# Attention and two expert layers on one core: transposes of the probabilities ahead of the scores, value products a group later

### Which function is being tuned?

```python
def attention(q, k, v):                 # (2, 8, 768, 64) each
    k_sum = k.reshape(B, H, nb, 32, D).max(axis=3)
    v_sum = v.reshape(B, H, nb, 32, D).mean(axis=3)
    near = where(|i - j| < 16, scale * q @ k.T, -1e9)        # 768 x 768
    far = scale * q @ k_sum.T + log(32)                      # 768 x 24
    a = softmax(concat([near, far]))
    return a @ concat([v, v_sum])
x = attention(q, k, v) as (1536, 512)
x = (silu(x @ w_gate) * (x @ w_val)) @ w_out                 # d_ff 1536
h = x @ w_in                                                 # d_ff 2048
return ((a0 + a1*h + a2*h^2 + a3*h^3) / (1 + |b0*h| + |b1|*h^2 + 1e-6)) @ w2_out
```

### What does the change do?

The scores of a group run three groups ahead instead of two, behind the transposes of the probabilities of the current group and those of the tiles; the value product of the group before is last in the step. `pT` has two places. A second output bank serves groups 17 and 19. The masks are written as quadrants of 64 x 64, each in its own part of the array, and the logarithm of the block size is added to the summaries' columns in four further products. The first weights come in parts of 256, 512 and 768 columns, the first two behind other windows of values; the first gate block is cut in quarters over four steps; the first gate and value products stand a step earlier. Tiles of k and the last of q are turned a step earlier in part. The diff, cut:

```diff
         split_nat = [place.rearrange("p h r d -> p (h r d)").rearrange("p (r h d) -> p r h d", r=2, h=H)
                      for place in nat]
         probs = carve(3 * HP * KEYS).rearrange("p (s h c) -> p s h c", s=3, h=HP)
-        pT = sb("pT", [P, HP, P])
+        pT = sb("pT", [P, 2, HP, P])
         assert used[0] <= KT * F2
...
               w1o_raw[:, 0:HP * S].rearrange("p (h s) -> p h s", h=HP)]
         ident = sb("ident", [P, P])
-        pick = sb("pick", [P, P], BF16)
+        pick = sb("pick", [P, TQ], BF16)
+        ones = sb("ones", [P, TQ], BF16)
+        logs = sb("logs", [P, NS], BF16)
         masks = sb("masks", [P, 3, KEYS], BF16)
         avg = sb("avg", [P, NTILE, NS])
         bias = sb("bias", [P, 3, HP])
...
         pT_bank = psum[:, 7, :].rearrange("p (h c) -> p h c", h=HP)
+        def o_bank_number(g):
+
+            return 5 if g % 2 and min(TWO_OUTPUTS) <= g <= max(TWO_OUTPUTS) else 6
+
         def o_bank(g):
-            return psum[:, 6, 0:HP * TQ].rearrange("p (h c) -> p h c", h=HP)
+            return psum[:, o_bank_number(g), 0:HP * TQ].rearrange("p (h c) -> p h c", h=HP)
         def vs_part(n, j):
             return psum[32 * j:32 * j + NS, bank_number(n), j * P:(j + 1) * P]
...
             return psum[:, 4 + m % 2, :]
-        W_PARTS = 3
+        W_PARTS = [(0, 2 * P), (2 * P, F1 // 2), (F1 // 2, F1)]
         W1O_PARTS = [(0, 2), (2, 4), (4, FT1)]
-        FP = F1 // W_PARTS
-        assert FP % (2 * P) == 0
+        assert all(lo % (2 * P) == 0 for lo, _ in W_PARTS)
         ident_ready = sem("ident_ready")
         idle_ready = sem("idle_ready")
         win_ready = sem("win_ready")
...
         N1 = NBLK * FT1
         N2 = NBLK * FT2
         LAG = 3
-        K_STEPS = [3, 4, 5, 6, 7, 8]
-        Q_STEPS = {2: (1, 2), 3: (6, 8), 4: (9, 10), 5: (15, 16)}
-
-        WEIGHTS_BEHIND = [13, 15, 18, 20]
+        Q_LAST = 15
+        K_STEPS = [3, 4, 5, 5, 6, 7]
+        AHEAD = 3
+        TWO_OUTPUTS = range(Q_LAST + 2, N_G - 4)
+        Q_STEPS = {2: (1, 2), 3: (6, 8), 4: (9, 10), 5: (Q_LAST - 1, Q_LAST)}
+
+        WEIGHTS_BEHIND = [14, 15, 21, 23]
         FIRST_TURNS = [("k", n) for n in range(NTILE)] + [("q", 0)]
         START = FIRST_TURNS + [("v", n) for n in range(NTILE)]
...
                     found.append(halves("q", n)[steps.index(g)])
             if b + 1 < B:
-                if i in K_STEPS:
-                    m = K_STEPS.index(i)
-                    found.append(("k", b + 1, m // 2, m % 2))
+                found += [("k", b + 1, *divmod(m, 2)) for m, step in enumerate(K_STEPS) if step == i]
                 if i == NG - 1:
                     found += [x for n in range(NTILE - 1) for x in halves("v", (b + 1) * NTILE + n)]
             if b > 0 and i == 0:
...
                          w_in[:, u, LO].rearrange("p (m c) -> p m c", m=2 * KT)],
                         gv_raw[:, :, ds(j * (2 * P) + u * P, P)], b * FT1 + j * 2 + u, w_in_hi, w_in_lo)
+            def first_low(i):
+                if i < KT - 1:
+                    pool.wait_ge(first_hi, i + 1)
+                else:
+                    pool.wait_ge(w_in_hi, 1)
+                ms = slice(2 * i, 2 * i + 2)
+                nc.gpsimd.tensor_tensor(w_in[:, 0, LO].rearrange("p (m c) -> p m c", m=2 * KT)[:, ms],
+                                        gv_raw[:, ms, 0:P],
+                                        w_in[:, 0, HI].rearrange("p (m c) -> p m c", m=2 * KT)[:, ms].bitcast(F32),
+                                        ALU.subtract).then_inc(w_in_lo if i == KT - 1 else first_lo, 1)
+
             def spread_value_sums(g):
                 pool.wait_ge(vsum_copied, HP * (g // NG + 1))
                 if g >= VS:
...
                 if 0 < g % NG < VS:
                     spread_value_sums(g)
-                if N_G - 3 <= g < N_G - 1:
-                    cut_low1(0, 0, g - (N_G - 3))
+                if N_G - 7 <= g < N_G - 3:
+                    first_low(g - (N_G - 7))
+                if g == N_G - 2:
+                    cut_low1(0, 0, 1)
             def cut_low1_out(b, j, u):
                 cut_low([w_o[:, u, HI], w_o[:, u, LO]],
...
                 nc.scalar.copy(w_in[:, u, HI].rearrange("p (m c) -> p m c", m=2 * KT),
                                gv_raw[:, :, ds(j * (2 * P) + u * P, P)]).then_inc(w_in_hi, 1)
+            def first_high(i):
+
+                if i == 0:
+                    act.wait_ge(w1_in[0], 32)
+                    act.wait_ge(w_in_free, 1)
+                ms = slice(2 * i, 2 * i + 2)
+                nc.scalar.copy(w_in[:, 0, HI].rearrange("p (m c) -> p m c", m=2 * KT)[:, ms],
+                               gv_raw[:, ms, 0:P]).then_inc(w_in_hi if i == KT - 1 else first_hi, 1)
+
             def exponentials(g):
                 act.wait_ge(bias_ready, g + 1)
                 if g >= 3:
...
             take_halves(-1)
             exponentials(0)
             exponentials(1)
+            take_halves(0)
             for g in range(N_G):
+                if g + 2 < N_G:
+                    exponentials(g + 2)
+                if g >= 1:
+                    take_halves(g)
+                if g == N_G - 2:
+                    silu_gate(0, 0, 0)
                 if g >= 1:
                     high_x(g - 1)
-                take_halves(g)
-                if g + 2 < N_G:
-                    exponentials(g + 2)
-
-                if g == N_G - 5:
-                    act.wait_ge(w1_in[0], 32)
-                    cut_high1(0, 0, 0)
-                if g == N_G - 4:
+
+                if N_G - 8 <= g < N_G - 4:
+                    first_high(g - (N_G - 8))
+                if g == N_G - 3:
                     cut_high1(0, 0, 1)
-                if g == N_G - 2:
-                    silu_gate(0, 0, 0)
             high_x(N_G - 1)
             def cut_high1_out(b, j, u):
...
             def copy_pT(g):
                 dve.wait_ge(pT_ready, g + 1)
-                if g >= 1:
-                    dve.wait_ge(o_ready, g)
-                nc.vector.tensor_copy(pT[0:KEYS], pT_bank[0:KEYS]).then_inc(pT_copied, 1)
+                if g >= 2:
+                    dve.wait_ge(o_ready, g - 1)
+                nc.vector.tensor_copy(pT[0:KEYS, g % 2], pT_bank[0:KEYS]).then_inc(pT_copied, 1)
             def low_x(g):
                 dve.wait_ge(xh_copied, g + 1)
...
             max_and_bias(1)
             invert_total(0)
             copy_value_sums(0)
+            max_and_bias(2)
+            invert_total(1)
             for g in range(N_G):
+                copy_pT(g)
+                if g >= 2:
+                    low_x(g - 2)
+                if g + AHEAD < N_G:
+                    max_and_bias(g + AHEAD)
                 if g + 2 < N_G:
-                    max_and_bias(g + 2)
-                if g + 1 < N_G:
-                    invert_total(g + 1)
-                if g >= 1:
-                    low_x(g - 1)
+                    invert_total(g + 2)
                 if g > 0 and g % NG == 0:
                     copy_value_sums(g)
-                copy_pT(g)
                 take_keys(g)
+            low_x(N_G - 2)
             hidden1(0, 0, 0)
             low_x(N_G - 1)
...
                     pe.wait_ge(exp_ready, HP * (g - 1))
                 banks = score_banks(g)
                 kind = 0 if i == 0 else 2 if i == NG - 1 else 1
-                for a in range(2):
-                    mm(banks[:, a, :, 0:KEYS], pick[:],
-                       masks[:, kind, :].unsqueeze(1).to_broadcast([P, HP // 2, KEYS]), start=True, stop=False)
+                tiles = [(slice(a * D, (a + 1) * D), slice(c * TQ, (c + 1) * TQ), a)
+                         for a, c in ((0, 0), (1, 1), (0, 1), (1, 0))]
+                for side, to, a in tiles:
+                    mm(banks[to, a, :, 0:KEYS], pick[side],
+                       masks[side, kind, :].unsqueeze(1).to_broadcast([D, HP // 2, KEYS]), start=True, stop=False)
+                for side, to, a in tiles:
+                    mm(banks[to, a, :, TK:KEYS], ones[side],
+                       logs[side].unsqueeze(1).to_broadcast([D, HP // 2, NS]), start=False, stop=False)
                 at = slice(g % GT * TQ, (g % GT + 1) * TQ)
                 for j in range(HP // 2):
                     for a, c in ((0, 0), (1, 1), (0, 1), (1, 0)):
...
                     pe.wait_ge(vsum_copied, HP * (g // NG + 1))
                 elif g % NG < VS:
                     pe.wait_ge(vsum_spread, (VS - 1) * (g // NG) + g % NG)
-                if g >= 1:
-                    pe.wait_ge(xl_ready, g)
+                before = max((e for e in range(g) if o_bank_number(e) == o_bank_number(g)), default=None)
+                if before is not None:
+                    pe.wait_ge(xl_ready, before + 1)
                 for h in range(HP):
                     for a in range(2):
                         c = (2 * h + a) * D
                         row = h // (HP // 2) * TQ
```

(70 more changed lines are left out.)

### What does the profiler show before the change?

One profiled execution on the slowest core, in us unless ns is written; L12 is line 12 of the kernel. 1 busy time (PEld: TensorE's weight loads), 2 busy tenths in 40 slices (PEclk: granted clock), 3 DMA queues, 4 the chain that ended last, 5 costly groups with the idle time before them and its releaser, 6 DMA issues.

```text
span 642.2 us, 9976 instructions
## 1 busy us (share of the span) xinstructions
PE 628.7 (98%) x3574; PEld 511.6 (80%) x3575; DVE 387.2 (60%) x600; ACT 353.9 (55%) x716; POOL 360.5 (56%) x296
## 2 busy tenths in 40 slices
PE   8998899999999999999999999999999999999998
PEld 5776678888888888888888887888888888888886
DVE  4787843222242222242222259999989888888886
ACT  5886832222232222232222268887787777887775
POOL 3646644444444444444444447777767777677763
PEclk9999999999999999999999999999999999999999
DMA  9999996000000000000000060000010000000001
GB/s 250 210 206 249 242 352 268 0 1 0 0 1 0 0 0 0 0 0 0 0 0 0 2 227 0 2 1 1 1 66 2 0 1 1 34 33 0 1 1 67
DMA packets 56180, 35.60 MB, mean 55 GB/s; under 512 B 38224, under 2 KB 47440, under 8 KB 55632
## 3 DMA queue, kind: packets, MB, share of 16 engines
q1 hardware_dynamic: 56144, 35.13, 19.1%
HBM read 31.98 MB, written 3.15 MB: 55 GB/s over the span
## 4 chain that ended last, share of the span: by engine, by line
PE 87%; DVE 6%; DMA 3%; ACT 1%; POOL 1%; issue 1%; SPq 0%; DVEq 0%; POOLq 0%; ACTq 0%
PE psum L1065 16%; PE psum L1067 16%; PE psum L1066 16%; PE psum L1143 6%; PE psum L1145 6%; PE psum L1144 6%; PE psum L1040 5%; PE psum L1039 5%; PE psum L1038 5%; DMA arena<-in_q 2%; PE psum L1026 2%; PE psum L980 1%; DMA arena<-in_k 1%; PE psum L1001 1%; DVE raw L759 1%
## 5 line engine op out<-in xcount | busy, mean ns | idle before, releaser
L1065 PE MATMUL psum<-xh,w_in 128*128 128x512 f32 (+1 forms) x480 | 187.4, 390 | 0.8 <-POOL w_in L465 0.8
L1066 PE MATMUL psum<-xl,w_in 128*128 128x512 f32 (+1 forms) x480 | 186.8, 389 | 0.0
L1067 PE MATMUL psum<-xh,w_in 128*128 128x512 f32 (+1 forms) x480 | 186.8, 389 | 0.0
L465 POOL TENSOR_TENSOR w_o<-raw,w_o 128x512 fp32r<-128x512 f32 x84 | 109.0, 1298 | 117.4 <-ACT w_o L610 84.7
L826 DVE TENSOR_TENSOR arena<-psum,arena 128x512 f32<-128x512 f32 x36 | 24.9, 691 | 189.8 <-PE psum L1067 189.8
L465 POOL TENSOR_TENSOR w_in<-raw,w_in 128x1024 fp32r<-128x1024 f32 x36 | 86.3, 2397 | 71.8 <-ACT w_in L571 71.8
L1065 PEld LDWEIGHTS psum<-xh,w_in 128*128 128x128 f32 x480 | 90.1, 188 | 20.4 <-POOL w_in L465 1.2
L1067 PEld LDWEIGHTS psum<-xh,w_in 128*128 128x128 f32 x480 | 90.1, 188 | 18.8
L1066 PEld LDWEIGHTS psum<-xl,w_in 128*128 128x128 f32 x480 | 90.1, 188 | 18.7
L610 ACT CAST w_o<-raw 128x512 fp32r (+1 forms) x36 | 22.4, 625 | 125.8 <-PE psum L1040 125.8
L528 POOL TENSOR_TENSOR arena<-arena 128x512 f32<-128x512 f32 x48 | 62.3, 1298 | 43.7 <-ACT arena L683 43.7
(11 more groups left out here) (82 smaller groups left out, 1000.8 us busy)
## 6 DMA issues: line engine op xcount, KB each, us to landing
arena<-in_v SPq DMA_DIRECT2D x24, 192.0 KB, 5.1
arena<-in_moe_w_in SPq DMA_DIRECT2D x1, 4096.0 KB, 17.1
raw<-in_moe_w_gate SPq DMA_DIRECT2D x3, 1024.0 KB, 7.0
raw<-in_moe_w_val SPq DMA_DIRECT2D x3, 1024.0 KB, 8.5
raw<-in_moe_w_out SPq DMA_DIRECT2D x1, 3072.0 KB, 10.9
out<-raw SPq DMA_DIRECT2D x12, 256.0 KB, 2.2
arena<-in_k SPq DMA_DIRECT2D x4, 512.0 KB, 6.0
raw<-in_moe_w_out SPq DMA_DIRECT2D x4, 512.0 KB, 6.3
```

What stands on the lines that cost most here:

```text
L465: nc.gpsimd.tensor_tensor(dst[LO], src, dst[HI].bitcast(F32), ALU.subtract).then_inc(lo_done, 1)
L1065: mm(bank, wh, xh[:, m, tok], start=(m == 0), stop=False)
L1066: mm(bank, wh, xl[:, m, tok], start=False, stop=False)
L1067: last = mm(bank, wl, xh[:, m, tok], start=False, stop=(m == KT - 1))
```

### How long did it take before?

| | us |
|---|---|
| median of 3 runs (643.61 to 646.91) | 643.89 |
| the profiled execution | 644.27 |
| its span | 642.2 |
| TensorE busy in the span | 628.7 |
| TensorE busy in 0 to 20 | 17.01 |
| in 20 to 30, 30 to 40, 40 to 50 | 9.46, 9.02, 9.59 |
| in 50 to 60, 60 to 70, 70 to 80 | 8.81, 8.02, 8.59 |
| in 80 to 120 | 39.70 |
| in 120 to 300 | 180.00 |

### Faster or slower?

Run time went up by 0.79%.

| | before | after |
|---|---|---|
| median, us (7 runs each) | 643.69 | 649.25 |
| range of the runs, us | 643.25 to 646.91 | 647.05 to 649.87 |
| the profiled execution, us | 644.27 | 649.62 |
| its span, us | 642.2 | 647.8 |
| its mean granted clock | 1.00 | 0.994 |

The ratio is 1.0079, with a 95% interval of 1.0063 to 1.0095: slower by 0.8%, where the forecast was 0.6% faster. The time lies outside the range.

The account below looks back on a forecast made before the run. TensorE, 98% busy, was taken as the bound, so only its attention-stage idle and busy time counted: 643.9 - 3.1 (copy wait) - 1.5 (masks) = 639.3, with 0.9 given back 640.2 us; range 636.8 to 644.2.

Parts of the forecast that it names:

- with two copies the 0.68 us copy leaves this ring: Late attention groups: a second, earlier-made copy of the turned probabilities leaves the pace-setting loop between value products; all 3.1 us wait gained.
- A bound that was too high: Attention groups without turns can't get much shorter than 2.2 us, since VectorE has about 2.1 us of work in each.
- give-back: Attention stage: 0.9 us returned from the gain, because VectorE is nearly full in groups without turns and transfers fill the stage.
- The wait for q's tile: Attention stage: TensorE's 1.7 us wait for this load stays, because the load comes late by itself.
- The masks: Attention stage: 8.8 us of wide mask products become eight quadrant products a group, 7.7 us or less; 1.5 us taken as gained.
- The strongest way to the other side: ScalarE waits in order for the first weight part, 1 MB taking 4 to 5 us: 645 us; any slower result 0.10.

### Why was the prediction wrong?

**The main cause.** The change put the copy of the turned probabilities of group g ahead of the low half of group g-2 in VectorE's order. The value product of the next group needs that low half, because there is one output bank for nearly all groups. So the low half waits for the copy, and the copy for the transposes of a group that isn't needed yet. TensorE waited 5.4 us for low halves, and groups without tiles to turn took 2.47 us instead of 2.21 us. With those two operations swapped and nothing else, the wait fell to 0.9 us and the time from a ratio of 1.0079 to 1.0015, 4.1 us, though in the profiles some of that is a fall of TensorE's clock at the end of the stage that did not come again. With the second weight block cut earlier and the k tiles turned at their old steps as well, the swap was worth 3.6 us (0.9983 against 1.0039), and both of those profiles have a granted clock of 1.00.

**The step that failed: "with two copies the 0.68 us copy leaves this ring".** The forecast saw a ring set the pace of the late groups, from a value product over the high half on ScalarE, the low half and the turned copy on VectorE, to the next value product; it took the second copy of the turned probabilities to cut the turned copy out, and counted the whole wait for it, 3.1 us, as gained. By the data it did leave: the wait for the copy went from 3.1 us to nothing. On VectorE it did not. By the starts in the timeline the ring became 0.61 us from a value product to the transposes, 0.69 us from there to the copy, 0.61 us from the copy to the low half and 0.56 us from there to the next value product, 2.47 us in all. The order was in the diff, and the forecast read only which buffer each wait was for. In the trace the low half's input was ready at 67.54, and it started at 68.36, behind the copy. The Trainium skill, "Perfetto Trace Analysis", section "Tensor Engine Instruction (MATMUL, LD_WEIGHTS)", says that ScalarE, VectorE and GpSimd take their instructions strictly in order; the trace agrees, with those 0.82 us.

**A bound that was too high.** The forecast held that groups without tiles to turn can't get much shorter than 2.2 us, because VectorE has about 2.1 us of work in one. With the two operations on VectorE swapped, two such groups in a row took 1.89 us each. The 2.1 us are a sum of records that overlap; from one low half to the next lay 1.90 us.

**What the forecast left out: the end of the stage.** It didn't count the early gate product, and so put its effect at nothing. But the second weight block's cut on ScalarE stood behind the high half of group 20, which now came only behind that gate product, and GpSimd's 2.38 us for the same block stood ahead of the last division. TensorE waited 0.87 and 1.21 us, the second of them again with the copy ahead of the low half, and in the profiled execution the clock fell behind it. With the cut moved ahead of that high half alone, the 0.87 us went and the 1.21 us stayed; the kernel took 647.36 us, by the ratios 1.6 us less, which their intervals can't tell from nothing.

**The k tile: a give-back that was too small.** The forecast gave back 0.9 us for transfers and full engines. The tile of k that was turned a step earlier was there at 38.2 us, as before the change, so TensorE reached it sooner and stood 2.0 us instead of 1.0 us. In the profile the clock fell behind that too. With the k tiles turned at the old steps alone, the kernel took 646.65 us, by the ratios 2.2 us less; how much of that is the clock isn't shown. The wait for q's tile, forecast to stay at 1.7 us, was 0.6 us.

**The clock: not in the sum.** Behind the two stops TensorE ran 3.1 us at 0.50 and 3.7 us at 0.54 of its clock. That is 3.1 x 0.50 + 3.7 x 0.46 = 3.3 us of full speed. Of the seven runs, the one whose mean clock was 1.0 took 647.05 us, the others, at 0.994 to 0.997, 648.33 to 649.87 us; so, as far as one run shows it, most of the loss is there without the clock, and some 2 us of the median come from it. Among runs at 0.999 or 1.0 the median was 644.03 us with VectorE's order swapped alone (six runs) and 646.15 us with the k tiles back alone (six runs). In the profiles TensorE's idle time in the whole span rose from 13.5 to 19.4 us; with 3.3 us of clock that makes 9.2 us against 5.6 us measured. The other 3.6 us are work that TensorE did in less time; the masks below take 3.4 us off its busy time, and no run splits the rest.

**The masks: right in sign, but work saved was not time saved.** Taken at 1.5 us. With VectorE's order, the cut and the k tiles all mended, the quadrants were worth 0.5 us (a ratio of 0.9983 with them, 0.9991 with the wide masks of before), not told apart from nothing. TensorE's busy time fell by more, from 627.8 us with the wide masks to 624.4 us, and an early group was 0.09 us shorter, some 2 us over 23 groups as an estimate. Most of that became waiting: from 23.5 us to the last value product TensorE waited 6.6 us instead of 5.1 us, 3.4 instead of 2.6 us of it for GpSimd and 1.7 instead of 0.8 us for one k tile. Within a group, too, part of the saving is lost: ahead of the masks, where TensorE goes from whole-array turns to quadrants, it takes 0.10 us longer. The Trainium skill, "TensorEngine Tiling (Array Packing)", section "Key Properties", says that a change of the tiling mode drains TensorE; the 0.10 us are in keeping with that, though no run here takes the change of mode by itself.

**The strongest way to the other side was another one.** The forecast named ScalarE waiting for the first weight part, for 645 us in all. That part was there in time: the first quarter was cut at 69.91 us right behind the high half, without a wait for a transfer. The time given for this way was also too small.

**What held.** The time of the stage passed one to one into the whole: all 5.6 us of the profiles were lost ahead of the first product with `hid`. With the three places mended the kernel took 642.68 us, 1.1 us (0.17%, interval 0.03 to 0.31%) below the kernel before: so mended, the change is worth that much here, and not the 3.7 us forecast. Waits are left in it: the longest for GpSimd's division, 0.89 us, came because the division stood behind a cut of the first gate block in GpSimd's order, though its input had been ready for 1.31 us.

### What carries over to other kernels?

Before a wait is counted as gained, write down the new order of each engine that the loop passes through, and follow the ring through these orders and not through the buffers alone: a second buffer frees a copy from its reader, and the copy then holds up whatever is queued behind it. Put first, in each engine's step, what the next step of the bounding engine needs, and last what is made ahead of time. When an earlier consumer meets a transfer that lands at the same time, the gain turns into one longer stop.

### What did the runs show of the hardware?

A stop of 2 us was followed by a loss beyond itself: in the profile of the change TensorE's granted clock was 1.00 up to the end of the stop at 38.2 us and 0.99 from 38.3 to 39.5 us, and then 0.50, 1.2 GHz, from 39.5 to 42.6 us, while it was fully busy (3.10 of 3.10 us). The kernel before, with 1.0 us of wait at the same tile, kept 1.00 in its profile. The profiles of the four experiments with the k tiles at their old steps have no fall there, the change and the two experiments with the new steps all have it.

The fall near 90 us is in the profile of the change and in none of the experiments, and what decides it stays open. The stop alone does not: with only the k tiles put back, TensorE worked 1.92 of 4.00 us from 84 to 88 us, as little as in the change from 86.4 to 90.4 us, and the clock stayed at 1.00 behind it. Nor is it the same in every run of a kernel: the mean clock was 0.997 in 3 of 31 runs of the kernel before, 0.994 to 0.997 in 6 of 7 runs of the change, and 0.999 or 1.0 in all ten runs with the three places mended.
